# A fused recurrence, gated block and expert block on one core: three pieces of TensorE work move across the seams between the stages

## What was changed

Three moves, on all engines that take part:

- ScalarE takes out the second value tile (`relu_v(0, 1)`) directly behind the first, where before the copy of the turned `vu` stood between them and the rest of the loop's last turn followed.
- TensorE does `values(0, 0)` ahead of the last chunk's `outputs_state`, where it stood behind it.
- `hidden(0, 0)`, the first expert tile, and its `relu` stand ahead of the last sequence's sixth `outs` and its copy, where they stood behind it. Each piece of the last sequence's routing now stands one expert tile later on TensorE, ScalarE, VectorE and GpSimd, except that VectorE's `fetch_w1(0, 1)` goes ahead of `choose`.

```diff
@@ -1191,10 +1191,10 @@
                     turn_state(now)
                 now = CHUNKS + LEAD
                 unknowns(now)
-                outputs_state(now)
                 pe.wait_ge(own_d, CHUNKS)
                 pe.wait_ge(gated.loaded, 16 * gated.transfers)
                 gated.values(pe, 0, 0)
+                outputs_state(now)
                 pe.wait_ge(vu_done, now)
                 turn_vu(now)
                 gated.fold(pe, woutT, wgl, A[:, 1], folded)
@@ -1275,7 +1275,8 @@
                         store(act, c - 1)
                     if is_chunk(c):
                         if c == CHUNKS - 1:
-                            gated.relu_v(act, 0, 0)
+                            for i in range(2):
+                                gated.relu_v(act, 0, i)
                         act.wait_ge(ld_r, 32 * (c + 1))
                         drain(turned(vu_d), D[:, :, :], vT_f, c + 1 + LEAD, vu_d_done)
                     if is_chunk(x):
@@ -1295,7 +1296,6 @@
                     if is_chunk(x):
                         act.wait_ge(yy_f, x + LEAD)
                         drain(cols(kb_tok), cols(kb_next[:, x % 2]), kn_d, x + 1, kt_d)
-                gated.relu_v(act, 0, 1)
                 gated.copy_strips(act, A[:, 1], folded, strips_d)
                 for i in range(2, 4):
                     gated.relu_v(act, 0, i)
@@ -1559,13 +1559,13 @@
         routing = self.routing
         for e in range(EXPERTS):
             self.weights.enter(pool, e)
-        self.peeled(pool, self.put, 0, 3)
+        self.peeled(pool, self.put, 0, 4)
         routing.scatter(pool, self.LAST)
-        self.peeled(pool, self.put, 3, 4)
+        self.peeled(pool, self.put, 4, 5)
         routing.fill_blank_rows(pool, range(0, 4))
-        self.peeled(pool, self.put, 4, 5)
+        self.peeled(pool, self.put, 5, 6)
         routing.fill_blank_rows(pool, range(4, EXPERTS))
-        self.peeled(pool, self.put, 5, self.PEELED * self.SLOTS)
+        self.peeled(pool, self.put, 6, self.PEELED * self.SLOTS)
         self.every_tile(pool, self.put)
         for n in range(2):
             pool.wait_ge(self.s_put[n], 16 * len(range(n, self.S, 2)))
@@ -1621,20 +1621,23 @@
     def tensor(self, pe):
         gated, routing = self.gated, self.routing
         for i in range(TILES):
+            if i == TILES - 1:
+                pe.wait_ge(gated.h_out, GROUPS2 * BATCH)
+                pe.wait_ge(routing.first_known, 1)
+                self.hidden(pe, 0, 0)
             gated.outs(pe, self.LAST, i)
             if i == 3:
                 pe.wait_ge(gated.vs_out, PRODUCTS * BATCH)
             if i >= 3 and i < 5:
                 self.turn_x(pe, 0, i - 3)
-        pe.wait_ge(gated.h_out, GROUPS2 * BATCH)
-        pe.wait_ge(routing.first_known, 1)
-        self.hidden(pe, 0, 0)
+        self.peeled(pe, self.tile_pe, 0, 1)
         routing.turn_rows(pe, self.LAST)
-        self.peeled(pe, self.tile_pe, 0, 2)
+        self.peeled(pe, self.tile_pe, 1, 2)
+        self.peeled(pe, self.tile_pe, 2, 3)
         routing.turn_back(pe, self.LAST)
-        self.peeled(pe, self.tile_pe, 2, 3)
+        self.peeled(pe, self.tile_pe, 3, 4)
         routing.count(pe, self.LAST)
-        self.peeled(pe, self.tile_pe, 3, FIRST - 1)
+        self.peeled(pe, self.tile_pe, 4, FIRST - 1)
         pe.wait_ge(routing.all_known, 1)
         self.peeled(pe, self.tile_pe, FIRST - 1, self.PEELED * self.SLOTS)
         self.every_tile(pe, self.tile_pe)
@@ -1669,20 +1672,22 @@
         act.sem_inc(self.xt_out, self.FREE)
         act.sem_inc(self.h_out, self.FREE)
         for i in range(TILES):
+            if i == TILES - 1:
+                self.relu(act, 0, 0)
             gated.copy_out(act, self.LAST, i)
             if i >= 3 and i < 5:
                 self.turned_x(act, 0, i - 3)
-        self.relu(act, 0, 0)
+        self.peeled(act, self.tile_act, 0, 1)
         routing.copy_rows(act, self.LAST)
         routing.split_rows(act, self.LAST)
-        self.peeled(act, self.tile_act, 0, 1)
+        self.peeled(act, self.tile_act, 1, 2)
         routing.join_rows(act, self.LAST)
-        self.peeled(act, self.tile_act, 1, 2)
-        routing.copy_expert(act, self.LAST)
         act.wait_ge(routing.first_known, 1)
         self.peeled(act, self.tile_act, 2, 3)
+        routing.copy_expert(act, self.LAST)
+        self.peeled(act, self.tile_act, 3, 4)
         routing.copy_counts(act, self.LAST)
-        self.peeled(act, self.tile_act, 3, FIRST - 3)
+        self.peeled(act, self.tile_act, 4, FIRST - 3)
         routing.until_all(act)
         act.wait_ge(routing.all_known, 1)
         self.peeled(act, self.tile_act, FIRST - 3, self.PEELED * self.SLOTS)
@@ -1723,16 +1728,17 @@
         dve.sem_inc(self.y_out, self.FREE)
         dve.wait_ge(routing.first_known, 1)
         self.fetch_w1(dve, 0, 0)
+        self.fetch_w1(dve, 0, 1)
         routing.choose(dve, self.LAST)
-        self.fetch_w1(dve, 0, 1)
+        self.peeled(dve, self.tile_dve, 0, 2)
         routing.scan(dve, self.LAST)
-        self.peeled(dve, self.tile_dve, 0, 2)
+        self.peeled(dve, self.tile_dve, 2, 3)
         routing.weigh(dve, self.LAST)
-        self.peeled(dve, self.tile_dve, 2, 3)
+        self.peeled(dve, self.tile_dve, 3, 4)
         routing.place(dve, self.LAST)
-        self.peeled(dve, self.tile_dve, 3, 4)
+        self.peeled(dve, self.tile_dve, 4, 5)
         routing.other_tiles(dve)
-        self.peeled(dve, self.tile_dve, 4, FIRST - 2)
+        self.peeled(dve, self.tile_dve, 5, FIRST - 2)
         dve.wait_ge(routing.all_known, 1)
         self.peeled(dve, self.tile_dve, FIRST - 2, self.PEELED * self.SLOTS)
         self.every_tile(dve, self.tile_dve)
```

## What the kernel has to compute

```python
# 1. a recurrence over the positions, per batch and head
y[:, :, t] = einsum('bhd,bhde->bhe', rt, state)
Sa = einsum('bhde,bhe->bhd', state, at)
state = state * wt[:, :, None, :] - einsum('bhd,bhe->bhde', Sa, bt) + einsum('bhd,bhe->bhde', vt, kt)

# 2. a gated block: 320 -> 1024, mixed over positions, 512 -> 320
h = maximum(x @ w_in, 0); u, v = h[..., :512], h[..., 512:]
v_n = (v - mean(v)) / sqrt(var(v) + 1e-6)
v_s = einsum('ts,bsd->btd', w_spatial, v_n) + b_spatial[None, :, None]
x = (u * v_s) @ w_out

# 3. an expert block: one of 8 experts for each token
fresh_e = argmax(logits[b, s])
e = fresh_e if s == 0 or local_gate[b, s] < 0.5 else prev_e
out[b, s] = softmax(logits[b, s])[e] * (maximum(x[b, s] @ w1[e], 0) @ w2[e])
```

## Baseline

| | before |
|---|---|
| time, median of 3 runs | 935.85 us (935.64 to 936.87) |
| the profiled execution's own time | 933.83 us |
| its span in the profile | 932.1 us |
| busy: PE, DVE, ACT, POOL | 915.0, 477.5, 251.5, 256.1 us |
| share of PE in the chain that ended last | 98% |
| mean granted TensorE clock | 0.991 |

### Profiler output for the unedited kernel

One profiled execution on the slowest core, in us unless ns is written; L12 is line 12 of the kernel. 1 busy time (PEld: TensorE's weight loads), 2 busy tenths in 40 slices (PEclk: granted clock), 3 DMA queues, 4 the chain that ended last, 5 costly groups with the idle time before them and its releaser, 6 DMA issues.

```text
span 932.1 us, 54066 instructions
## 1 busy us (share of the span) xinstructions
PE 915.0 (98%) x24654; PEld 710.4 (76%) x24655; DVE 477.5 (51%) x1026; ACT 251.5 (27%) x531; POOL 256.1 (27%) x232
## 2 busy tenths in 40 slices
PE   7999999999999999999999999999999999999997
PEld 6899999999999984545545545568888888888885
DVE  5478777877787643745455455463352222222230
ACT  0244444444444432102112112112212121212120
POOL 6454555455545551000020020020350111111011
PEclk8899999999999999999999999999999999999999
DMA  4235554554454322950110110329221110101000
GB/s 118 67 128 165 164 159 152 168 153 127 122 153 133 98 73 56 322 165 1 52 42 1 51 43 0 112 90 322 71 94 37 33 39 28 30 23 35 29 30 4
DMA packets 61477, 86.01 MB, mean 92 GB/s; under 512 B 22786, under 2 KB 41038, under 8 KB 61424
## 3 DMA queue, kind: packets, MB, share of 16 engines
q1 hardware_dynamic: 37232, 63.30, 22.2%
q10 hardware_dynamic: 21168, 13.32, 5.3%
q0 software_dynamic: 3024, 8.72, 2.6%
HBM read 72.47 MB, written 14.45 MB: 93 GB/s over the span
## 4 chain that ended last, share of the span: by engine, by line
PE 98%; issue 1%; ACT 0%; DVE 0%; POOL 0%; DVEq 0%; POOLq 0%; ACTq 0%
PE ps_D L1610 14%; PE ps_D L305 8%; PE ps_G L1592 6%; PE ps_E L1592 6%; PE ps_B L317 6%; PE ps_E L1096 5%; PE ps_A L305 4%; PE ps_B L223 3%; PE ps_G L1599 3%; PE ps_E L1094 3%; PE ps_D L1131 3%; PE ps_D L1068 3%; PE ps_G L223 3%; PE ps_D L1170 3%; PE ps_E L223 3%; PE ps_A L1073 2%
## 5 line engine op out<-in xcount | busy, mean ns | idle before, releaser
L1610 PE MATMUL ps_D<-room,hT 128*128 x496 | 138.8, 433 | 0.0
L1610 PEld LDWEIGHTS ps_D<-room,hT 128*128 128x128 f32 x496 | 91.9, 190 | 34.7
L1553 POOL DMA_INDIRECT out<-y,token x31 | 34.8, 1123 | 254.9 <-DVE y L1718 184.0
L661 POOL DMA_INDIRECT sorted_rows<-rows,slot x24 | 23.9, 995 | 237.7 <-DVE slot L653 231.6
L1718 DVE TENSOR_SCALAR y<-ps_D,x_in 128x320 f32<-128x320 f32 x31 | 17.0, 549 | 125.5 <-PE ps_D L1610 125.5
L1654 ACT ACTIVATE hT<-ps_G 128x512 f32<-128x512 f32 x31 | 18.5, 598 | 216.1 <-PE ps_E L1599 216.1
L1701 DVE COPY w_own<-room 128x1024 f32 x62 | 44.3, 720 | 63.0 <-PE ps_G L1592 34.4
L1350 DVE STREAM_TRANSPOSE room<-room 128x256 f32<-128x256 f32 x96 | 42.3, 441 | 48.1 <-ACT room L1237 48.1
L1592 PEld LDWEIGHTS ps_G<-xTt,w_own 128*128 128x128 f32 x496 | 60.0, 192 | 5.3 <-issue 1.0
L1592 PE MATMUL ps_G<-xTt,w_own 128*128 128x128 f32 x496 | 60.6, 275 | 0.6 <-ACT hT L1654 0.6
L1592 PE MATMUL ps_E<-xTt,w_own 128*128 128x128 f32 x496 | 60.5, 275 | 0.0
(11 more groups left out here) (260 smaller groups left out, 1769.8 us busy)
## 6 DMA issues: line engine op xcount, KB each, us to landing
room<-in_moe_w SPq DMA_DIRECT2D x8, 1280.0 KB, 14.0
room<-in_moe_w SPq DMA_DIRECT2D x8, 1024.0 KB, 11.3
room<-in_vt SPq DMA_DIRECT2D x24, 320.0 KB, 3.8
room<-in_kb SPq DMA_DIRECT2D x46, 160.0 KB
x_in<-sorted_rows ACTq DMA_DIRECT2D x27, 161.0 KB, 2.2
room<-in_vo SPq DMA_DIRECT2D x24, 160.0 KB, 4.0
room<-in_rg SPq DMA_DIRECT2D x48, 80.0 KB
room<-in_r SPq DMA_DIRECT2D x48, 80.0 KB
```

The source lines that it names most:

```text
L1553: pool.indirect_dma_start(out=self.out[:, :], out_offset=bass.IndirectOffsetOnAxis(ap=side.token[:, u:u + 1], axis=0), in_=side.y[:, u % 2 ...
L1610: mm = pe.matmul(self.ps_y[:, u % 2], side.hT[:, u % 2, f, :], self.weights.w2[:, bass.ds(e, 1), f, :], start=(f == 0), stop=(f == self.NF ...
```

## Expected

TensorE, busy 98% of the span, was taken to bound the kernel at both places changed; removing three waits on ScalarE, 0.4 + 0.9 + 0.6 = 1.9 us, from 935.85 gave 933.95, predicted as 934.0 us, range 932.9 to 935.6.

## Measured

Run time stayed within half a per cent, down by 0.28%.

| | before | after |
|---|---|---|
| time, median | 936.45 us (8 runs, 935.38 to 938.13) | 933.42 us (8 runs, 932.14 to 934.84) |
| ratio, 95% interval | | 0.9972 (0.996 to 0.9983) |
| the profiled execution's own time | 933.83 us | 933.73 us |
| its span | 932.1 us | 932.0 us |
| busy: PE, DVE, ACT, POOL | 915.0, 477.5, 251.5, 256.1 us | 915.1, 477.1, 251.7, 257.6 us |

The medians lie 3.0 us apart; the ratio, which is not that of the two medians, gives a gain of 2.6 us, and its interval 1.6 to 3.7 us. The two profiled spans differ by 0.1 us all the same: the profiled execution of the kernel before (933.83 us) was shorter than each of the eight timed ones beside it. So a span says little here, and the traces are compared stretch by stretch.

What follows compares the result with a forecast made beforehand.

Steps and rivals of the forecast that it cites:

- the two seams: The places the change touches: last unknowns to first product, and the last sequence's outs into the expert tiles; 1.9 us together.
- TensorE sets the pace on both sides of each seam: At both places changed, TensorE is the bound, busy 98% of the span; behind each the other engines hang on it.
- a removed wait is kept: Behind both places changed, the other engines move forward with TensorE, so nearly all of the 1.9 us arrives.
- the wait ahead of the last chunk's outputs from the state: Last outputs_state (line 1142) waits 0.4 us for ScalarE's copy of the turned state; with values(0, 0) ahead it goes.
- the wait for the second value tile: Next value pair waits 0.9 us, its tile held up by ScalarE's 1.02 us copy of turned vu; goes whole.
- the wait for the first expert tile's relu: Second expert tile waits 0.6 us for the relu (line 1654); with about 2.3 us of outs between, it goes.
- The sum of 1.9 us: The three TensorE waits on ScalarE, 0.4 + 0.9 + 0.6 us, taken from 935.85 us to give 933.95 us.
- the routing, one tile later, holds nothing up: Last sequence's routing, 9.5 us later, still leaves some 17 us between the last blank rows and ScalarE's fetch of tile 11.
- one might hold up a tile by 3 us: A routing piece such as scan or place on VectorE ahead of the next weights: 937 us, held unlikely.

Runs made afterwards that it cites:

- The two seams alone: Two kernels against before: one with only the value tile and value pair moves, 933.60 us; one with only the expert tile and routing moves, 934.24 us.
- the first seam alone: Against before: second value tile taken out directly behind the first, first value pair ahead of the last outputs_state, expert block unchanged; 933.60 us, ratio 0.9981.
- the second values alone: Against before: only ScalarE's taking out of the second value tile directly behind the first, outputs_state still ahead of the first value pair; 934.62 us, ratio 0.9981.

## Looking back

### Why the prediction was right

The main cause is that TensorE, busy 98% of the span, no longer waits for ScalarE at three places. It is shown by the stretches around the two seams, which are 1.4 and 0.66 us shorter, 2.1 us together, against a timed gain of 2.6 us (1.6 to 3.7).

- That TensorE sets the pace on both sides of each seam and that a removed wait is kept: right. The work between the first product and the last sequence's first outputs took 236.6 us in all eight traces, and from the eighth expert tile's second product to the end it took 222.5 to 222.7 us, so what was gained ahead of each was kept. The recurrence's loop gave nothing: from the third chunk's unknowns, at 42 to 43 us, to the last chunk's it took 303.2 to 303.7 us in all eight.
- 0.4 us, the wait ahead of the last chunk's outputs from the state, and 0.9 us, the wait for the second value tile, both to go whole: right. From the last unknowns to the first product it took 35.5 us before and 34.1 us after, in each of two traces of each. With only the second value tile taken out earlier it took 34.6 us, so 0.9 us is this move's and 0.5 us that of the value pair put first. Both together, alone in the kernel, were timed at 1.8 us less than before (0.9 to 2.6).
- 0.6 us, the wait for the first expert tile's relu: right in mechanism and size. With the first expert tile moved ahead of the last outputs the way to the sixth expert tile's second product was 0.66 us shorter. Alone it was timed at 0.7 us less (1.6 less to 0.1 more), which doesn't exclude zero; the stretch shows it.
- The sum of 1.9 us and 934.0 us: the median was 933.42 us, and the gain 2.6 us with an interval of 1.6 to 3.7, which holds the sum. The two seams alone, 1.8 and 0.7 us, add to 2.5 us, within intervals of 0.9 us each way. That the median lies only 0.6 us from the forecast is in part luck: the kernel before came out at 936.45 us and not at the 935.85 us that the forecast started from, and the medians lie 3.0 us apart and not 1.9; the two pull against each other. What the time gained beyond the 2.1 us of the stretches lies within the interval and isn't explained.
- That the routing, one tile later, holds nothing up: this step was incomplete. It weighed the blank rows against the fetch of tile 11, and there the slack was as ample as it said: after the change the last blank rows leave at 703.06 us, and the fetch is at 719.64. Of VectorE's pieces ahead of the next weights it said only that one might hold up a tile by 3 us, and held that unlikely. One of them was the tight place, with 0.6 to 0.7 us: VectorE's table for the later tiles (`other_tiles`, 6 us) ahead of a weight copy. In the first trace of before this copy began at 683.03 us, with TensorE needing it at 685.23; when the work ahead of the table came 2 us late, TensorE waited. All three traces with the new order and no further edit have the wait there. With the weight copy put ahead of the table the eighth tile had no wait, but the ninth had one of 0.60 us. The traces show no net cost to the change, since a second trace of before, the first seam alone and the second values alone lose time at the same work. Over the four traces of the old order the way from the last sequence's first outputs to the eighth expert tile's second product was 92.9 us on average (91.8 to 93.7), over the three of the new order 92.0 us (91.9 to 92.1). The difference, 0.85 us, is 0.66 us of the removed wait and 0.2 us by which the stalls happened to be shorter; with so few traces this last part isn't settled.
- What stays open: the kernel with the whole change and the weight copy ahead of the table has none of the three waits and the same stretches as the whole change, yet its time was 934.24 us, only 0.9 us below before (0.1 to 1.8), and 1.7 us above the whole change (932.54 us) on the same chip. Its one trace, of a short execution (931.93 us), doesn't show why. So kernels can lie 1 to 2 us apart for a reason that these stretches don't hold, and the timed 2.6 us can't be put down to the three waits to within a microsecond.
- Why the profiles before and after have the same span: the first profile of before missed the stalls (none, against 1.65 us in its second profile), and in that of after the recurrence's last unknowns began 1.15 us later. This start lay between 344.94 and 346.66 us in eight traces, though the loop is the same in all of them. On average it was 345.75 us in the three traces whose first seam is as before and 345.83 us in the five others, so the 1.15 us is the spread between executions.

The Trainium skill, "Perfetto Trace Analysis", section "Optimization Strategy", advises to find the gaps on the most-contended engine and the semaphore that ends each. Here the trace agrees: the three gaps that the waits of TensorE named sum to 1.9 us, and the kernel with their removal was timed at 2.6 us less (1.6 to 3.7).

### What to carry to other kernels

Where one engine is busy 98% of the span, its few waits that name another engine are a price list: put independent work of that engine between the producer and the wait, and let the other engine take out both buffers of a pair before it turns to anything else. When a chain of small steps is moved by one slot on in-order queues, weigh the slack of every queue that carries it, not only that of its last consumer; here the tight place was a 6 us table ahead of a weight copy, in the old order as in the new. For a change of 0.2% two profiles of each kernel are worth more than one: cut them at fixed instructions and compare the stretches, since the spans of one kernel lay 2.8 us apart: 1.65 us of this among the first expert tiles, 1.1 us ahead of the last unknowns.

### What the runs showed of the hardware

ScalarE and VectorE can be released well after TensorE's own records say that the awaited matmuls have ended. In the second trace of before (timeline):

```profile
672.31 0.55 PE L1578 MATMUL ps_A<-ident,x_in 128*128 128x128 f32 x3
...
674.15 0.60 ACT L1654 ACTIVATE hT<-ps_G 128x512 f32<-128x512 f32 x1 [6.21 <-remote]
674.20 0.43 DVE L1705 COPY w_rest_own<-room 128x512 f32 x1 [2.07 <-remote]
...
691.90 0.55 PE L1578 MATMUL ps_A<-ident,x_in 128*128 128x128 f32 x3
...
695.25 0.60 ACT L1654 ACTIVATE hT<-ps_G 128x512 f32<-128x512 f32 x1 [10.85 <-remote]
695.30 0.67 DVE L1705 COPY w_rest_own<-room 128x512 f32 x1 [3.02 <-remote]
```

The turn of line 1578 follows the awaited matmuls on TensorE, yet relu and weight copy start, both at once, 1.8 and 3.4 us later; at 682.06, between the two, relu started 0.3 us after it. Seven of the eight traces have such releases, all among the first ten expert tiles, and each time GpSimd was issuing its indirect DMAs (about 1 us each) just then. In the first trace of before it issued them as well and nothing came late, so they alone don't decide it. That they are the cause was not tested, and whether the signal is late or TensorE's records are early isn't settled.

The Trainium skill, "Perfetto Trace Analysis", section "Summary: the profiler window per engine type", says that a TensorE record ends at an estimated time and leaves out the spreading of the semaphore. The rows agree in so far as the gap of 1.8 to 3.4 us lies behind the recorded end; they don't show which of the two it is.

The other thing is the recurrence's start. The third chunk's unknowns (line 1108) started at 41.60 us in the trace of the kernel with only the second value tile taken out earlier and at 43.35 us in the second trace of before, the two that differ most. Behind this point the loop takes the same time to within 0.5 us (303.2 to 303.7), so nearly all of the 1.7 us by which its end varied arises ahead of it. There each trace has pauses of 0.3 to 2.7 us put down to "issue", in its first 27 us: at lines 1118 and 1062 in all eight, at lines 1094, 1096 and 1099 in some, and of other lengths each time. The granted clock differs there too: from 10 to 20 us it was 0.70 in the first trace of before, 0.67 in that after and 1.00 in the second of before, and from 30 to 345 us it was 1.00 in each. The pauses alone don't give the spread: the second trace of before had 8.0 us of them against 5.4 in the first and was 1.1 us later at the last unknowns, but the kernel with the weight copy ahead of the table had 7.0 us and the earliest last unknowns of all (344.94). What causes them isn't settled.
